# Routing done block by block inside the dense layer, and two expert tiles started before the list of rows is complete

## The chip, the cores and the metric

One core of a Trainium2 chip runs the whole program. The metric is the time of one execution on the device in microseconds; the median of several executions counts. TensorE (PE; PEld is its weight load), VectorE (DVE), ScalarE (ACT), GpSimd (POOL) and SyncE (SP) each run their own program and meet at semaphores. DMAs are issued here by SP and by GpSimd.

## What is computed

```python
# attention: 8 batches x 8 heads, 576 positions, 64 wide, 128 random features
phi(x): proj = x @ w_phi;  proj -= max|proj|;  return [exp(proj), exp(-proj)]
kv = phi(k).T @ v;  z = sum of phi(k);  out = (phi(q) @ kv) / (phi(q) @ z + 1e-6)
# x: 4608 rows of 512
h = x @ w_in            # 512 -> 2048
x2 = (h * cos(h)) @ w_out
# 8 experts, one for each row
logits = x2 @ w_gate + modality_bias[modality_id]
e = argmax(logits);  gate = softmax(logits)[e]
out[row] = gate * (relu(x2[row] @ w1[e]) @ w2[e])      # 512 -> 1024 -> 512
```

## The kernel before

There are three stages, each a `Block` of the program: an engine starts the next one when all engines have ended the one before.

Attention: 32 pairs of heads, in a software pipeline of steps (`pipeline`, L193). In one step TensorE projects the three chunks of a new pair (`project(c)`; q on one half of its rows, k on the other), turns the projections of the pair before (`transpose_q(c)`), sums its keys and values (`key_values(h)`) and forms numerators (`numerators(c)`, the tile `ps_num`); the order is written out at L362. ScalarE has its own written order of exponentials (`exp_k`, `exp_q`) and copies of the denominators. SP also loads one piece of the dense weights for each step; GpSimd splits it into a high and a low half.

Dense layer: nine blocks of 512 rows. In a block, 16 slices f of 128 columns: `hidden(i, f)` makes a slice of h in 12 matmuls, ScalarE and VectorE turn it into g = h cos h and split it, `outputs(i, f)` adds its share of the output in 12 matmuls. Meanwhile ScalarE and GpSimd split the weights of one expert a block, piece by piece (tile `e_split`, two buffers; SP loads a piece and stores the two halves to DRAM). The output rows of block i-1 are copied to `x2`, stored, and multiplied with the gate weights in slices 3 to 11 of block i; `choose(i)` (slice 12) finds each row's expert, `count(i)` (slice 13) counts rows for each expert within a partition. The last block's routing follows behind the last matmul, with nothing beside it.

Experts: one stretch of VectorE's program turns counts into a place for every row: it ranks all 4608 rows, and builds one-hot tables (`in_tile`, `of_tile`, `at_tile`, L1393 to L1398, with help from GpSimd), which 36 products of TensorE (L1242) turn into three lists for each tile: rows to fetch, rows to store, gates. The tiles of 128 rows are ordered by expert; an expert's tiles make a turn. Making the plan (L1411 to L1431) tells every engine which turn a tile belongs to. `tile_loop` (L1129) runs the tiles: GpSimd fetches the rows of tile t+2 with an indirect DMA (L1206); TensorE turns them (L1252), multiplies with w1 (`ps_hid`, L1276), with w2 for the tile before (`ps_out`, L1289), and turns the hidden values (L1300). SP loads the split weights of a turn, 8 MB in 8 parts, into one of two buffers (L1165), the third turn's when the first turn's last tile is done. At least one tile is given to expert 0.

Of the kernel before, what the change touches and what calls it, by code (L numbers as in the profile page):

```python
# [7 lines left out]
def attention_then_two_moe_layers(  # L8
# [13 lines left out]
    F32 = mybir.dt.float32  # L22
# [8 lines left out]
    DM, FF = w_in.shape  # L31
# [6 lines left out]
    P = 128  # L38
# [10 lines left out]
    SLOT_TILES = RT + NE - 1  # L49
# [5 lines left out]
    SKIP = 8192.0  # L55

    x_dram = nc.dram_tensor("x_transposed", (PAIRS_PER_BATCH, P, BATCH, SEQ), F32, kind="Internal").ap()
    x2_dram = nc.dram_tensor("x2_rows", (ROWS, DM), F32, kind="Internal").ap()
    ws_dram = nc.dram_tensor("expert_weights_split", (NE, P, PIECES, 2, 512), F32, kind="Internal").ap()

    w_in_v = w_in.rearrange("(p k) f -> p (k f)", k=KD)
    w_out_v = w_out.rearrange("(t p) d -> t p d", p=P)
    x_blocks = x_dram.rearrange("h p b s -> (h p) (b s)").rearrange("(p k) n -> p k n", k=KD)
    x2_blocks = x2_dram.rearrange("(i j p) d -> i p j d", j=BT, p=P)
# [11 lines left out]
    with ctx:  # L76
# [3 lines left out]
        def new_sem(name):  # L80
# [8 lines left out]
        N_COL, N_THR, N_KEY, N_ROW, N_ORG = 0, P, P + RT, P + RT + NE, P + 2 * RT + NE  # L89
        N_ALL = N_ORG + RT  # L90
        PER_ROW = (BT + RT) * NE
        room = persistent("room", [P, max(2 * SEQ + 4 * P, 4 * PER_ROW + P + N_ALL)], F32)

        less, chosen, cum, row_bias = (room[:, n * PER_ROW:(n + 1) * PER_ROW].rearrange("p (r e) -> p r e", e=NE)
                                       for n in range(4))
        earlier = room[:, 4 * PER_ROW:4 * PER_ROW + P]

        numbers = room[:, 4 * PER_ROW + P:4 * PER_ROW + P + N_ALL]  # L100
# [3 lines left out]
        row_id = numbers[:, N_ROW:N_ORG]  # L104
        token_id = numbers[:, N_ORG:N_ALL]


# [5 lines left out]
        small = place[:, QK + FEAT:QK + FEAT + 6 * TILES]  # L113
        w_raw = place[:, KD * BLK - 512:KD * BLK]
# [5 lines left out]
        dense_weights = ExitStack()  # L120
        win_s = dense_weights.enter_context(nc.sbuf_tensor("w_in_split", [P, FT, 2, 512], F32R))
        wout_s = dense_weights.enter_context(nc.sbuf_tensor("w_out_split", [P, FT, 2, 512], F32R))
        with ExitStack() as a:
# [82 lines left out]
            with nc.Block() as block:  # L206

                @block.sync
                def _(sp):
                    def load_constants():  # L210
                        for at in (0, DH):
                            sp.dma_start(phi[at:at + DH, :], w_phi).then_inc(phi_in, 16)
                        sp.dma_start(gate_w[:, :, :], w_gate.rearrange("(k p) e -> p k e", p=P)).then_inc(phi_in, 16)
# [24 lines left out]
                    sp.wait_ge(w_lo_done, PAIRS)  # L238
                    for s in range(2):
                        sp.wait_ge(xo_stored[s], 16 * (PAIRS // 2 - 1))  # L240
# [1267 lines left out]
```

## Time and profile before

| | us |
|---|---|
| median of 3 runs | 1815.35 |
| lowest, highest | 1815.33, 1817.62 |
| the profiled execution | 1817.52 |
| its span, first to last instruction | 1815.6 |
| TensorE busy in the span | 1740.6 |
| VectorE, ScalarE, GpSimd busy | 1146.5, 753.4, 416.5 |

In the profile a row of the timeline gives start and duration in us, the engine, the line of the kernel, the operation, the tile written and those read, and in brackets the idle time of the engine before it and what ended it. Runs of the same instruction are merged (x4). Matmuls overlap in the pipeline, so a row's duration is longer than its distance to the next one; distances between starts are the better measure. A wait for several semaphores is put down to the one that came last by the profile, which can be the wrong one. The span falls into attention (to about 427 us), the dense layer (431 to 1261), the routing, and 39 expert tiles.

### The profile page before, as it was taken

The page shows a single profiled execution, that of the slowest core. Times are in us where ns is not written, and L with a number is a line of the kernel's source. Part 1 is how long each engine was busy: PE and PEld are TensorE (multiplying, and loading weights), DVE is VectorE, ACT ScalarE, POOL GpSimd, SP SyncE. Part 2 cuts the span into 40 slices and gives each one's busy share as a digit, 9 for nine tenths or more (in the row PEclk, how much of TensorE's full clock was granted, in tenths as well). Part 3 has the DMA queues.
Part 4 walks back from the last instruction along what each step waited for, and adds up shares of the span by engine and source line. Part 5 has one row for each costly group of instructions (what it writes and reads, how often), then busy time and mean ns, then how long its engine had stood idle before and what let it go on. Part 6 is the DMA issues. An engine that isn't in the chain of part 4 may idle for free. (4 is left out here: it accounts for less than half of the span.)

```text
span 1815.6 us, 30175 instructions
## 1 busy us (share of the span) xinstructions
PE 1740.6 (96%) x9360; PEld 1441.5 (79%) x9361; DVE 1146.5 (63%) x1829; ACT 753.4 (41%) x1707; POOL 416.5 (23%) x544
## 2 busy tenths in 40 slices
PE   8999999996999999999999999998499999999997
PEld 7888888884888888888888888887478888888885
DVE  6888888885867777777777777765622222222222
ACT  6776777773444444444444444433011111111111
POOL 2222222222323232323232323100211212212111
PEclk9999999998999999999999999999699999999999
DMA  4434344432444444444444444300672115111510
GB/s 155 158 121 159 127 151 140 138 113 100 150 171 157 168 153 167 156 165 159 149 169 150 173 147 178 122 1 23 258 276 113 46 35 226 41 40 46 221 41 28
DMA packets 75947, 240.20 MB, mean 132 GB/s; under 512 B 9390, under 2 KB 9518, under 8 KB 70768
## 3 DMA queue, kind: packets, MB, share of 16 engines
q1 hardware_dynamic: 66928, 209.87, 32.4%
q0 software_dynamic: 8960, 29.63, 4.6%
q8 instruction: 27, 0.44, 0.1%
q14 instruction: 32, 0.26, 0.0%
HBM read 144.04 MB, written 96.21 MB: 132 GB/s over the span
## 5 line engine op out<-in xcount | busy, mean ns | idle before, releaser
L753 PE MATMUL ps_h<-x_hi,w_in_split 128*128 128x512 f32 x1152 | 384.5, 395 | 9.2 <-DVE x_lo L961 9.2
L766 PE MATMUL ps_y<-w_out_split,g_hi 128*128 128x512 f32 x1152 | 356.0, 390 | 5.5 <-DVE g_lo L975 5.2
L702 POOL TENSOR_TENSOR e_split<-e_split 128x512 fp32r<-128x512 f32 x128 | 165.4, 1292 | 475.4 <-ACT e_split L858 475.4
L753 PEld LDWEIGHTS ps_h<-x_hi,w_in_split 128*128 128x128 f32 x1152 | 217.7, 189 | 54.9 <-DVE x_lo L961 10.0
L766 PEld LDWEIGHTS ps_y<-w_out_split,g_hi 128*128 128x128 f32 x1152 | 215.7, 188 | 53.2 <-DVE g_lo L975 8.9
L852 ACT ACTIVATE angle<-angle,half_pi 128x512 f32<-128x512 f32 x144 | 104.5, 725 | 303.3 <-DVE angle L995 303.3
L753 PE MATMUL ps_h<-x_lo,w_in_split 128*128 128x512 f32 x576 | 225.7, 392 | 0.0
L766 PE MATMUL ps_y<-w_out_split,g_lo 128*128 128x512 f32 x576 | 224.7, 390 | 0.0
L1289 PE MATMUL ps_out<-w_sb,t_hi 128*128 x624 | 199.6, 401 | 1.8 <-DVE t_lo L1456 1.8
L1276 PE MATMUL ps_hid<-w_sb,r_hi 128*128 x624 | 176.1, 404 | 2.6 <-DVE r_lo L1436 1.8
L983 DVE TENSOR_SCALAR turns<-turns 128x512 f32<-128x512 f32 x144 | 73.5, 510 | 144.4 <-ACT turns L840 137.1
L338 PE MATMUL ps_kv<-vv,kp 128*128 128x128 f32 x1280 | 153.4, 276 | 0.0
L482 DVE RECIPROCAL rden<-rden 128x288 f32<-128x288 f32 x64 | 125.0, 1953 | 43.2 <-ACT rden L423 43.2
L338 PEld LDWEIGHTS ps_kv<-vv,kp 128*128 128x128 f32 x1280 | 148.0, 192 | 0.0
L840 ACT ACTIVATE turns<-ps_h 128x512 f32<-128x512 f32 x144 | 85.9, 597 | 132.8 <-PE ps_h L753 132.6
L1276 PEld LDWEIGHTS ps_hid<-w_sb,r_hi 128*128 128x128 f32 x624 | 115.7, 190 | 28.5 <-issue 3.2
L1451 DVE TENSOR_SCALAR place<-ps_out,gates 128x512 f32<-128x512 f32 x39 | 29.3, 751 | 171.4 <-PE ps_out L1289 171.4
L1289 PEld LDWEIGHTS ps_out<-w_sb,t_hi 128*128 128x128 f32 x624 | 114.4, 188 | 26.7 <-issue 2.0
L990 DVE SCALAR_TENSOR_TENSOR angle<-turns,angle 128x512 f32<-128x512 f32 x144 | 132.2, 918 | 4.9
L1444 DVE TENSOR_SCALAR place<-ps_hid 128x512 f32<-128x512 f32 x39 | 27.0, 692 | 170.0 <-PE ps_hid L1276 170.0
L409 ACT ACTIVATE kp<-ps_k,place 128x128 f32<-128x128 f32 x288 | 109.2, 379 | 49.8 <-DVE place L455 24.8
L1329 ACT ACTIVATE t_hi<-ps_t 128x512 fp32r<-128x512 f32 x78 | 42.4, 595 | 202.1 <-PE ps_t L1300 202.1
(179 smaller groups left out, 3026.5 us busy)
## 6 DMA issues: line engine op xcount, KB each, us to landing
expert_weights_split<-e_split SPq DMA_DIRECT2D x128, 512.0 KB, 2.6
w_sb<-expert_weights_split SPq DMA_DIRECT2D x40, 1024.0 KB, 6.2
e_split<-in_moe_w SPq DMA_DIRECT2D x128, 256.0 KB, 2.6
vv<-in_v_pad SPq DMA_DIRECT2D x32, 640.0 KB, 3.8
place<-in_qk_t SPq DMA_DIRECT2D x16, 576.0 KB, 5.9
qk<-in_qk_t SPq DMA_DIRECT2D x16, 576.0 KB, 6.0
x_transposed<-room POOLq DMA_DIRECT2D x32, 288.0 KB, 5.6
x_rows<-place SPq DMA_DIRECT2D x9, 1024.0 KB, 5.1
```

The costliest lines, as they stand in the source:

```text
L338: ins = nc.tensor.matmul(ps_kv[:, at:at + P], kp[mpar][:, (SPLIT - 1) * h + x, s, :], vv[mpar][:, SPLIT * h + x, :], start=(x == 0), stop= ...
L409: nc.scalar.activation(kp[p][:, at, 0, :], src, ACT.Exp, bias=k_neg[p][:, at:at + 1])
L482: nc.vector.reciprocal(rden[c][:, :], rden[c][:, :]).then_inc(rden_done, 1)
L702: nc.gpsimd.tensor_tensor(e_split[f % 2][:, 1, :], e_split[f % 2][:, 1, :].bitcast(F32), e_split[f % 2][:, 0, :].bitcast(F32), ALU.subtrac ...
L753: ins = nc.tensor.matmul(ps_h[bank(f)][:, :], w, x[:, c, :], start=(c == 0 and w is hi and x is x_hi[b]), stop=(c == KD - 1 and w is lo))
L766: ins = nc.tensor.matmul(ps_y[j][:, :], x, wout_s[:, f, s, :], start=(f == 0 and n == 0), stop=(f == FT - 1 and n == 2))
L840: nc.scalar.activation(turns[f % 2][:, :], ps_h[bank(f)][:, :], ACT.Copy, bias=ROUND, scale=1 / (2 * math.pi)).then_inc(scaled, 1)
L852: nc.scalar.activation(angle[f % 2][:, :], angle[f % 2][:, :], ACT.Sin, bias=half_pi[:, 0:1], scale=-1.0).then_inc(cos_done, 1)
L983: nc.vector.tensor_scalar(turns[b][:, :], turns[b][:, :], -ROUND, None, ALU.add).then_inc(turns_done, 1)
L990: nc.vector.scalar_tensor_tensor(angle[b][:, :], turns[b][:, :], -TWO_PI_LO, angle[b][:, :], ALU.mult, ALU.add).then_inc(rest_done, 1)
L1276: ins = nc.tensor.matmul(ps_hid[h][:, :], x[:, c, :], w(2 * c + h, s), start=(c == 0 and n == 0), stop=(c == KD - 1 and n == 2))
L1289: ins = nc.tensor.matmul(ps_out[:, :], x[:, c, :], w_down(W1P + c, s), start=(c == 0 and n == 0), stop=(c == KF - 1 and n == 2))
```

## The change

- `choose` and `count` work on one block at a time in small tiles. In slice 14 TensorE ranks the block's rows (`rank`: two products with a triangle of ones and with the running totals `tally`), in slice 15 VectorE turns ranks into cells of a table in DRAM (`place_rows`: cell = expert x 4608 + rank), and GpSimd scatters the block's row numbers there (`scatter`: four indirect DMAs of 128 numbers). The differences of the logits (`less`) are stored behind each row of x2, so that a row is 520 wide.
- The weights of expert 0 are loaded in the last dense block into the place of the dense input weights, a quarter after each four slices; for that the host lays `w_in` out in another order. Dense and expert weights share one tensor `w_all`.
- The last block's copies, transposes and gate products are written out anew: fp32 products with the gate weights, 16 of them, 8 columns wide.
- Behind the last dense block GpSimd reads the first two lists of expert 0 as they stand after eight blocks and fetches those rows. Tiles 0 and 1 are run on them, with static weights, while VectorE places the last block's rows and chooses the lists of the other tiles (`choose_lists`), GpSimd scatters and gathers the lists, and VectorE makes the plan between tile 0 and tile 1. A list that was not full is run again: `early` is the number of full early tiles.
- The gate is worked out for each tile from the fetched row (`weigh`), no longer for all rows at once. The one-hot tables and their products go.
- At the start three stores fill the table and the last rows of x2 with a number that no fetch takes, ahead of the load of the gate weights.
- In attention, TensorE's order and ScalarE's order within a step are changed.

```diff
                         for at in (0, DH):
                             sp.dma_start(phi[at:at + DH, :], w_phi).then_inc(phi_in, 16)
+                        sp.wait_ge(empty_made, 1)
+                        for h in range(2):
+                            sp.dma_start(table_fill[h], empty).then_inc(table_set, 16)
+                        sp.dma_start(x2_fill, empty[:, 0:FILL].unsqueeze(1).to_broadcast([P, BLK * WIDE // (P * FILL), FILL])
+                                     ).then_inc(table_set, 16)
                         sp.dma_start(gate_w[:, :, :], w_gate.rearrange("(k p) e -> p k e", p=P)).then_inc(phi_in, 16)
...
+                        key_values(0)
                         project(0)
+                        project(1)
                         transpose_q(0)
-                        key_values(0)
-                        project(1)
                         numerators(1)
...
                         exp_q(0)
-                        exp_k(now, 0)
                         denominators(1)
                         exp_q(1)
+                        exp_k(now, 0)
+                        exp_q(2)
                         exp_k(now, 1)
-                        exp_q(2)
                         denominators(0)
...
+                    def store_less(i):
+                        sp.wait_ge(routed4, ROUTE_STEPS * i + 3)
+                        sp.dma_start(less_blocks[i - 1, :, :, :], less).then_inc(less_stored, 16)
...
+                            if not split and f % (FT // KD) == FT // KD - 1:
+                                sp.wait_ge(h_done, FT * i + f + 1)
+                                for n in range(PARTS // KD):
+                                    load_part(sp, 0, ws_v[0], f // (FT // KD) * (PARTS // KD) + n)
+                            if f == PIECES - 2 and not first:
+                                store_less(i)
...
+                    def scatter(i):
+                        pool.wait_ge(cells_made, i)
+                        pool.sem_inc(scatter_started, 1)
+                        for j in range(BT):
+                            nc.gpsimd.indirect_dma_start(table_cells,
+                                                         bass.IndirectOffsetOnAxis(ap=cell_i[:, j:j + 1], axis=0),
+                                                         ids[:, j:j + 1], None, bounds_check=bound,
+                                                         oob_is_err=False).then_inc(scattered, 16)
...
+                    pool.wait_ge(h_done, FT * (NBLK - 1))
+                    for b in rows:
+                        nc.gpsimd.memset(b, 0.0).then_inc(late_cleared, 1)
+                    pool.wait_ge(scattered, 16 * BT * NBLK)
+                    for t in range(EARLY):
+                        pool.dma_start(early_f[:, t:t + 1], table_cells[t * P:(t + 1) * P, :]).then_inc(early_in, 16)
+                    pool.wait_ge(early_in, 16 * EARLY)
+                    nc.gpsimd.tensor_copy(fetch[:, 0:EARLY], early_f).then_inc(early_cast, 1)
+                    pool.wait_ge(early_cast, 1)
+                    pool.wait_ge(late_cleared, 2)
+                    pool.wait_ge(x2_stored, 16 * NBLK)
+                    pool.wait_ge(less_stored, 16 * NBLK)
+                    for t in range(EARLY):
+                        nc.gpsimd.indirect_dma_start(rows[t], None, x2_dram, ...).then_inc(fetched[t], 16)
...
+                    def rank(i):
+                        pe.wait_ge(counted_row, i)
+                        nc.tensor.matmul(ps_t[:, 0:NE], earlier, cum[:, BT, :], start=True, stop=False)
+                        nc.tensor.matmul(ps_t[:, 0:NE], ones[:, :], tally, start=False, stop=True).then_inc(ranked, 1)
...
+                    def place_rows(i):
+                        then = chain(i, CHOOSE_STEPS + COUNT_STEPS)
+                        dve.wait_ge(ranked, i)
+                        then(tt(first_cell, ps_t[:, 0:NE], cell_base, ALU.add))
+                        dve.sem_inc(placed, 1)
+                        then(tt(cell, cum[:, 0:BT, :], first_cell.unsqueeze(1).to_broadcast([P, BT, NE]), ALU.add))
+                        then(tt(cell, cell, chosen, ALU.mult))
+                        then(nc.vector.tensor_reduce(cell_f, cell, AX.X, ALU.add))
+                        dve.wait_ge(scattered, 16 * BT * i)
+                        then(cp(cell_i, cell_f))
+                        then(ts(ids, ids, float(BLK), None, ALU.add))
+                        then(tt(tally, tally, cum[:, BT, :], ALU.add))
+                        dve.sem_inc(cells_made, 1)
...
+                body(0, 0, None)
+                between()
+                body(1, 1, 0)
                 eng.wait_ge(plan_done, 1)
                 used = eng.value_load(plan[0:1, PLAN_TILES:PLAN_TILES + 1], min_val=RT, max_val=SLOT_TILES)
                 last = eng.value_load(plan[0:1, PLAN_LAST:PLAN_LAST + 1], min_val=RT - 1, max_val=SLOT_TILES - 1)
-                body(0, 0, None)
-                body(1, 1, 0)
...
+                    pool.wait_ge(cells_last, 1)
+                    for j in range(BT):
+                        nc.gpsimd.indirect_dma_start(table_cells, ...).then_inc(scattered, 16)
+                    pool.wait_ge(list_chosen, 1)
+                    pool.wait_ge(scattered, 16 * BT * (NBLK + 1))
+                    nc.gpsimd.indirect_dma_start(lists[:, :], None, table,
+                                                 bass.IndirectOffsetOnAxis(ap=list_i[:, 0:1], axis=0),
+                                                 bounds_check=last_list, oob_is_err=False).then_inc(listed, 16)
...
-                        if t is not None:
+                        first_after = isinstance(t, int) and t == EARLY - 1
+                        if first_after:
+                            turn_lists()
+                        elif t is not None:
                             transpose_rows(t + 1, 1 - odd)
...
+                        then(tt(full[:, :], counts[:, 0:1].to_broadcast([P, EARLY]), threshold[:, 1:1 + EARLY], ALU.is_ge))
+                        then(nc.vector.tensor_reduce(early[:, :], full[:, :], AX.X, ALU.add))
+                        then(ts(tiles[:, 0:1], tiles[:, 0:1], early[:, 0:1], float(EARLY), ALU.subtract, ALU.add))
...
+                    def make_slots():
+                        dve.wait_ge(list_turned, 1)
+                        then(nc.vector.memset(fetch[:, SLOT_TILES:SLOT_TILES + 2], int(EMPTY)))
+                        then(cp(fetch[:, EARLY:SLOT_TILES], ps_route[:, P + EARLY:P + SLOT_TILES]))
+                        dve.sem_inc(slots_done, 1)
+
+                    def weigh(t, odd):
+                        dve.wait_ge(likely_done, t + 1)
+                        nc.vector.tensor_reduce(total[odd][:, :], likely[odd][:, :], AX.X, ALU.add).then_inc(total_done, 1)
+                        dve.wait_ge(total_done, t + 1)
+                        ts(total[odd][:, :], total[odd][:, :], 1e-9, None, ALU.add).then_inc(guarded, 1)
+                        dve.wait_ge(guarded, t + 1)
+                        nc.vector.reciprocal(gate[:, odd:odd + 1], total[odd][:, :]).then_inc(gate_done, 1)
...
                     rows_low(0)
-                    tile_loop(dve, body)
+                    last_rows()
+                    choose_lists()
+                    weigh(0, 0)
+                    dve.wait_ge(x2_stored, 16 * (NBLK + 1))
+                    tile_loop(dve, body, between=make_plan)
```

## Rows read from the trace of the kernel before

**Rows 1.** The page, part 1: busy time of each engine, share, instructions.

```profile
PE 1740.6 (96%) x9360; PEld 1441.5 (79%) x9361; DVE 1146.5 (63%) x1829; ACT 753.4 (41%) x1707; POOL 416.5 (23%) x544
```

**Rows 2.** Stretches: length, busy us by engine, clock, DMA; dense block, before tile 0.

```profile
526.00:617.00 91.00, 91.00 (x413) 75.31 (x412) 70.39 (x118) 42.67 (x74) 25.81 (x20) 1.00 0.44 159
...
1306.00:1308.00 2.00, 1.12 (x4) 0.72 (x4) 0.49 (x2) 0.14 (x1) 0.55 (x1) 0.50 0.33 90
```

**Rows 3.** Timeline, from the last dense slice to the next program block.

```profile
1255.05 0.69 DVE L1003 TENSOR_TENSOR angle<-ps_h,angle 128x512 f32<-128x512 f32 x1 [0.19 <-ACT angle L852]
...
1260.28 0.39 PE L766 MATMUL ps_y<-w_out_split,g_lo 128*128 128x512 f32 x1
...
1273.83 0.77 DVE L928 TENSOR_TENSOR room<-room 128x8 f32<-128x8 f32 x4
...
1275.14 0.57 PE L1235 MATMUL ps_route<-room 128*128 128x8 f32 x2 [2.92 <-PEq L600]
1275.56 0.57 PE L1236 MATMUL ps_route<-room,ones 128*128 128x8 f32 x2
```

**Rows 4.** Timeline: first fetch, last operation of the plan, tiles 0 and 1.

```profile
1303.19 1.13 POOL L1206 DMA_INDIRECT place<-x_rows,fetch_now  x1 [0.96 <-POOL fetch_now L1203]
...
1306.20 0.32 DVE L1431 CAST plan<-turn_of_tile 128x43 int32<-128x43 f32 x1
...
1309.63 2.07 PE L1276 MATMUL ps_hid<-w_sb,r_hi 128*128 x4 [1.81 <-DVE r_lo L1436]
...
1320.79 1.20 PE L1276 MATMUL ps_hid<-w_sb,r_hi 128*128 x4 [0.77 <-DMA w_sb<-expert_weights_split]
```

**Rows 5.** Chain that ended last (start, length): tiles 2 and 38, all TensorE between.

```profile
1333.56 5.60 PE ps_hid L1276 x24
...
1783.92 5.60 PE ps_hid L1276 x24
```

**Rows 6.** Line L1206: duration in ns, minimum, median, maximum; time to landing.

```profile
L1206 POOL DMA_INDIRECT place<-x_rows,fetch_now x21: 1029/1049/1127, 1303.2 to 1787.0; - x21
...
DMA to landing us min/median/max: 3.3/3.5/7.5
```

**Rows 7.** Groups by line: stores of tiles; timeline of SP: the third turn's weights.

```profile
L1220 POOL DMA_INDIRECT out<-place,store_now x39 | 39.8, 1020 | 341.8 <-DVE place L1451 341.8
...
1345.38 0.86 SPq L1165 DMA_DIRECT2D w_sb<-expert_weights_split  x2
```

**Rows 8.** Timeline of TensorE in one step of attention.

```profile
212.88 2.20 PE L358 MATMUL ps_num<-eq,kvs 128*128 128x288 f32 x8 [0.17 <-ACT eq L393]
215.02 0.37 PE L312 MATMUL ps_q<-place,qk 64*128 64x128 f32 x1
...
215.23 0.27 PE L312 MATMUL ps_q<-place,qk 64*128 64x128 f32 x1
...
215.68 0.27 PE L312 MATMUL ps_q<-place,qk 64*128 64x128 f32 x1
...
215.89 0.55 PE L323 MATMUL ps_qT<-ident,pm 128*128 128x128 f32 x3
```

**Rows 9.** Timeline of the start; the page's DMA issues (KB each, us to landing).

```profile
2.64 0.59 SPq L213 DMA_DIRECT2D gate_w<-in_moe_w_gate  x1
...
5.59 0.55 PE L312 MATMUL ps_q<-place 64*128 64x128 f32 x1 [5.59 <-DMA gate_w<-in_moe_w_gate]
...
x_rows<-place SPq DMA_DIRECT2D x9, 1024.0 KB, 5.1
```

**Rows 10.** Timeline of GpSimd between attention and the dense layer.

```profile
427.19 0.54 POOL L281 DMA_DIRECT2D x_transposed<-room  x1 [11.02 <-DVE room L490]
...
431.20 0.89 POOL L668 IOTA turns<- 128x128 int32 x4 [3.48 <-POOLq L206]
```

**Rows 11.** Groups by line in attention (100:380); waits in a dense block (617:709).

```profile
L281 POOL DMA_DIRECT2D x_transposed<-room x23 | 13.3, 580 | 85.0 <-DVE room L490 85.0
...
DVE turns L983 <- ACT turns L840: 13.5, 13, 2.1
```

More of the change, by code:

```diff
@@ L30, in attention_then_two_moe_layers @@
     DH, FEAT = w_phi.shape
-    DM, FF = w_in.shape
+    FF, DM = w_out.shape
     ROWS = out.shape[0]
@@ L86, in attention_then_two_moe_layers, with part @@
         half_pi = persistent("half_pi", [P, 1], F32)
[L89 to L100, printed above, removed]
+        N_COL, N_THR, N_KEY, N_ROW = 0, P, P + RT, P + RT + NE
+        N_CELL, N_LIST, N_ALL = N_ROW + RT, N_ROW + RT + NE, N_ROW + RT + 2 * NE
+        room = persistent("room", [P, 2 * SEQ + 4 * P], F32)
+        used = [0]
+        def part(n):
+            used[0] += n
+            return room[:, used[0] - n:used[0]]
+        row_bias = part((BT + RT) * NE).rearrange("p (r e) -> p r e", e=NE)
+        earlier = part(P)
+        numbers = part(N_ALL)
+        less = part(BT * NE).rearrange("p (r e) -> p r e", e=NE)
+        chosen = part(BT * NE).rearrange("p (r e) -> p r e", e=NE)
+        cum = part((BT + 1) * NE).rearrange("p (r e) -> p r e", e=NE)
+        cell = part(BT * NE).rearrange("p (r e) -> p r e", e=NE)
+        tally = part(NE)
+        first_cell = part(NE)
+        cell_f = part(BT)
+        cell_i = part(BT).bitcast(I32)
+        ids = part(BT)
+        fetch = part(SLOT_TILES + 2).bitcast(I32)
+        early_f = part(EARLY)
         column = numbers[:, N_COL:N_THR]
@@ L499, in _ @@
                     pipeline(dve, step)
+        x_odd = ctx.enter_context(nc.sbuf_tensor("x_odd", [P, 2, KD, BLK], F32R))
+        late = x_odd[:, :, :, :].rearrange("p h k r -> p (h k r)").bitcast(F32)
+        rows = [late[:, n * WIDE:(n + 1) * WIDE] for n in range(2)]
         with ExitStack() as a:
@@ L895, in of, with chain @@
                         return bass.ds(BT * i + t, n)
-                    def choose(i, bank=ps_t):
-                        step = [0]
+                    def chain(i, after):
+                        step = [ROUTE_STEPS * i + after]
                         def then(ins):
@@ L904, in then, with choose @@
                             ins.then_inc(routed4, 1)
-                            dve.wait_ge(routed4, ROUTE_STEPS * i + step[0])
+                            dve.wait_ge(routed4, step[0])
+                        return then
+                    def choose(i, tail=False):
+                        then = chain(i, 0)
                         def wide(m):
@@ L1014, in body @@
                                     count(i)
+                                if f == TURN_AT + 4:
+                                    place_rows(i)
                         if not split:
@@ L1076, in attention_then_two_moe_layers @@
             plan = sb("plan", [P, PLAN_LAST + 1], I32)
-            fetch = sb("fetch", [P, SLOT_TILES + 2], I32)
-            store = sb("store", [P, SLOT_TILES], I32)
-            store_f = sb("store_f", [P, SLOT_TILES])
-            gates = sb("gates", [P, SLOT_TILES])
             fetch_now = sb("fetch_now", [P, 2], I32)
             store_now = sb("store_now", [P, 1], I32)
-            rows = [place[:, 0:DM], of_tile[:, :, :].rearrange("p r t -> p (r t)")[:, 0:DM]]
+            likely = [sb(f"likely{i}", [P, NE]) for i in range(2)]
+            total = [sb(f"total{i}", [P, 1]) for i in range(2)]
+            gate = sb("gate", [P, 2])
             r_hi = sb("r_hi", [P, KD, P], F32R)
@@ L1445, in body @@
                         if t is not None:
+                            if isinstance(t, int) and t == EARLY - 1:
+                                make_slots()
                             rows_low(t + 1)
```

494 lines of the change are left out of this document (279 added, 215 removed).

## The prediction, with its working

> **What bounds the kernel now.** I read the page's engine line first, then stretches, then the timeline between the dense layer and the expert tiles, then the chain that ended last. TensorE is busy 96% of the span [rows 1], and in a dense block all of it: 91.00 of 91 us [rows 2]. Expert tiles follow each other on TensorE alone, (1783.92 - 1333.56) / 36 = 12.51 us each, with every other engine waiting for it [rows 5]. So work taken off VectorE, ScalarE or GpSimd inside those stages is worth nothing, and work put on TensorE costs its full time. What is left is the stretch in which TensorE has little to do. Its last dense matmul ends at 1260.28 + 0.39 = 1260.67, which I call E. The choice for the last block ends at 1274.60 and the next program block starts at 1275.1, E+14.4 [rows 3]; VectorE's plan is ready at 1306.52; tiles 0 and 1 start at 1309.63 and 1320.79 [rows 4], tile 2 at 1333.56 = E+72.9 [rows 5]. From tile 2 on all is steady, so the change is worth what it takes off these 72.9 us, and what it adds elsewhere.
>
> **One more tile: +12.5.** Before, 39 tiles are stored, and the weights of the third turn are first issued at 1345.38 [rows 7], which waits for the last tile of the first turn, the second tile: expert 0 has two tiles, 129 to 256 rows. (The reference's inputs give it 227, of which 226 are in the first eight blocks.) The two early tiles see only those eight blocks. With 226 the first is full and the second is not, so `early` is 1 and `tiles[0]` = 2 - 1 + 2 = 3: the partly filled tile is run again from the complete list. The loop has 40 tiles, one more at 12.51.
>
> **From E to tile 2: -25.5.** I follow the slowest chain.
> - GpSimd's chain. g of the last slice ends at 1255.05 + 0.69, E-4.9; `place_rows` puts seven small VectorE operations of 0.77 / 4 = 0.2 us behind it [rows 3]: cells at E-3.5. Four indirect DMAs at 1.05 us each [rows 6] end at E+0.7; the last lands 3.5 after its issue [rows 6], E+3.1. Then two short list reads (0.6 and the same landing at most: E+6.8), a cast and the gap before an indirect issue (1.0: E+7.8), and two row fetches, the second landing at E+7.8+1.05+3.5 = E+12.4. No row shows a 4-byte scatter; I take the row fetch, the nearest. GpSimd seems to hold a block's end until its own DMA has landed: it issued at 427.19 and the next block began at 431.20, after 3.48 us put down to its queue [rows 10]. So the block begins at E+12.4.
> - The other chain to that point is the shorter routing: copy, transposes, copies, 16 small products and ten operations, 0.7+1.1+1.4+2.0 us and 16 products at 0.21 to 0.42 (0.42 is the pair's spacing at half clock [rows 3]): E+8.6 to E+11.9. It is late next if GpSimd is quicker.
> - In the block five products (2.1) come before tile 0's transposes; from landed rows to the first matmul took 1309.63 - 1303.19 - 3.5 = 2.9 [rows 4, 6]. Tile 0 starts at E+17.4, tile 1 11.2 later as before [rows 4], E+28.6. Under tile 0's products and the return of its low halves VectorE does `last_rows` and `choose_lists`, some 30 operations of 0.2 to 0.5, 7 us, and under tile 1 the plan; each would cost its own time if tile 0 ran at once.
> - Tile 1's 5.6 us end at E+34.2. Behind `turn_lists`, where TensorE now waits for the gathered list, its second product and transposes are queued (5.6+0.9, E+40.9); the list is issued near E+25 and is there by E+29, so that wait is nothing. `make_slots` follows tile 1's relu and the plan: E+35.6, the fetch of tile 2 is issued at E+36.8. SP, waiting for the plan, starts 8 MB of weights at the same moment, and landing is then nearer the 7.5 than the 3.3 of [rows 6]: 7.0, E+43.8. Transposes and splits, 2.2 more: E+46.0.
> - After such a wait the granted clock was 0.50, the lower of its two levels (1.2 GHz) [rows 2]. At that level the 5.60 us of a tile's first product [rows 5] would double; I put a quarter of this, 1.4, as the wait here is short. Tile 2 starts at E+47.4, 25.5 earlier. Ends: E+42 (landing 3.5, full clock) and E+60 (each of four chained DMAs at 7.5, low clock).
>
> **Attention, another order: -6.4.** A step lasts from 212.88 to the next `num`, 12.7 us, and TensorE stalls only 0.17 in it [rows 8]. But the first projection, on half of the rows, takes 0.21 where the others take 0.11 (215.02 to 215.23, then four in 0.45), and the change back takes 0.21 too (215.68 to 215.89). With two projection groups side by side one such pair of turns goes: 2 x 0.1 a step, 32 steps. TensorE's new first wait is `key_values(0)` on `exp_k(1)`, with `project` queued behind it; that exp (1.5 us) runs under the 2.1 us of `num`. Ends: +6 (the wait shows, 0.2 a step) and -13 (the 0.17 and other gaps go as well).
>
> **Ranks in the dense blocks: +3.6.** Eight times two products on the engine that is full. 0.42 each at half clock [rows 3], 0.21 at full, so 0.45 a block; ends +3 and +6. `choose`, `count` and `place_rows` lie in VectorE's waits, 13.5 us a block [rows 11]; `place_rows` needs 1.5, half of it beyond the wait at that slice and caught up in the next. If VectorE had none, 8 x 1.5. The scatters, 4.2 us a block of GpSimd, fall between the block's last piece and the next block's first; queued behind them are that piece's low half and its store. SP's `store_less` and its waits for hidden slices come when nothing due is behind them. I put 0.5 for all this.
>
> **The start: +3.5.** The first projection waits for the gate weights, issued at 2.64 and used at 5.59 [rows 9]. Three stores now stand ahead of them in SP's queue, the third of 1.06 MB. Low end three issues of 0.59, +1.8; high end a whole 1 MB transfer of 5.1 [rows 9] and a half more for its 520-byte pieces, +7. Transfers already run there, so nearer the middle.
>
> **Hidden at nothing:** per tile 0.2 us on ScalarE and 0.6 on VectorE for the gate, under 12.51 of TensorE [rows 5]; fetch rows 32 bytes longer; six iotas for five.
>
> **Sum.** -25.5 + 12.5 - 6.4 + 3.6 + 0.5 + 3.5 = -11.8. The profiled execution took 1817.5, its span and 1.9 around it; that gives 1805.7. The median of the runs shown is 2.2 lower, 1815.35: about 1804.
>
> **The rivals.**
> - A longer GpSimd chain takes the place of the one-hot tables. For it: five dependent DMAs, and landings of 5 to 7.5 beside weight loads [rows 6]; against: only the last is beside them. Tile 2 at E+58 instead of E+47.4: 1814, no change.
> - Everything short: fetch at 3.5, full clock (-5), the attention gaps go (-5), start +2 (-1.5): 1792. For it: the order in attention is rewritten on two engines at once; against: TensorE shows only 0.17 us of named wait a step.
> - Slower: the scatters are stretched by VectorE. The cost decides at the next block's second slice, whose weight piece can only be loaded once the first has been stored. VectorE is busy 70.39 of 91 us in a block [rows 2]; if GpSimd could issue only in the rest, 4.2 us become 18, 14 late, of which GpSimd's wait absorbs some 4 a piece and the double buffer as much again; a stall of 3 us in seven blocks makes 1825. Against: a GpSimd DMA issue took 0.58 in attention, with VectorE busier still, and 0.54 when VectorE had stopped [rows 10, 11]. The Trainium skill ("SBUF - State Buffer", section "SBUF: two separate sides") speaks for it: while certain VectorE operations hold the port shared with GpSimd, GpSimd cannot write descriptors, and a 0.62 us DMA took 3.1. By that figure, an estimate, four issues would be 10 us late a block; the rows here show 0.04.
> - The early tiles not run as said, or 39 tiles: then 1791, but the count of rows leaves no room for it (2 in 100, within the short case).
>
> **How the numbers follow.** Forecast (1797 to 1811.5) 0.53; everything short (under 1797) 0.19; long chain (1811.5 to 1819) 0.17; slower (beyond 1819) 0.11. Forecast's own range 1797 to 1811.5; reaching into the cases beside it until 2 in 10 are left out: 1791 to 1817. A measurement of this kernel tells about 0.2%, 3.6 us, from no change. Faster 0.72, same 0.17, slower 0.11.
>
> **What would show it.** 40 stores of `out`; the third turn's weights issued after the third tile. Tile 0 near 17 us, tile 1 near 29 and tile 2 near 47 us after the last dense matmul. Attention steps of 12.5. Dense blocks longer by 0.45. First projection near 9. A tile 2 that waits for something else than its fetch, weight pieces that ScalarE waits for in the dense blocks, or a `num` that waits longer than 0.2 would make the prediction wrong.

## The result, and the profile after

| | before | after |
|---|---|---|
| median, us | 1816.48 | 1831.68 |
| lowest, highest of four | 1815.33, 1819.3 | 1829.65, 1835.41 |
| the profiled execution, its span | 1817.52, 1815.6 | 1835.41, 1833.8 |

The changed kernel takes 1.0084 of the time of before, 95% interval 1.0072 to 1.0097: 15 us slower. The forecast was 1804 with a range from 1791 to 1817, so the sign was wrong and the time lies above the range. Four marks cut both spans into the same five stretches (us; "last dense" is the end of the last dense product, E of the prediction):

| stretch | before | after | difference | forecast |
|---|---|---|---|---|
| start to the first projection | 5.6 | 16.4 | +10.8 | +3.5 |
| to the first dense product | 427.1 | 415.6 | -11.5 | -6.4 |
| to the last dense product | 828.0 | 858.3 | +30.3 | +4.1 |
| to tile 2 | 72.7 | 54.3 | -18.3 | -25.5 |
| tile 2 to the end | 482.3 | 489.2 | +6.9 | +12.5 |
| sum | 1815.6 | 1833.8 | +18.2 | -11.8 |

(The 72.7 goes to the first product of tile 2 in the timeline; the 72.9 of the prediction was read from the chain that ended last.) No line is as forecast, and most of the loss is in the dense layer, where the forecast saw almost nothing. The engine line beside [rows 1] hides it: TensorE was busy a little less long, though it has a tile more to do.

```profile
PE 1737.4 (95%) x9407; PEld 1453.5 (79%) x9408; DVE 1163.7 (63%) x1994; ACT 759.5 (41%) x1749; POOL 456.0 (25%) x584
```

Stretches of the dense layer, columns as in [rows 2]. There TensorE was busy for all 91 us. Now single stretches have holes, and the mean granted clock is below 1 in the same stretches.

```profile
526.00:617.00 91.00, 91.00 (x414) 75.35 (x413) 70.72 (x122) 42.66 (x74) 25.85 (x20) 1.00 0.45 160
...
708.00:799.00 91.00, 88.68 (x395) 72.90 (x395) 69.13 (x119) 40.46 (x71) 28.84 (x23) 0.98 0.45 153
799.00:890.00 91.00, 82.84 (x364) 67.63 (x363) 63.75 (x102) 37.80 (x66) 27.22 (x22) 0.94 0.51 144
```

The start: SP's queue, the first product, and the DMA issues of the first 22 us (KB each, us to landing), to be held against [rows 9]. The gate weights, 16 KB, land after 11.8 us behind a 1 MB store that lands after 12.3; the first product names them as what it waited for.

```profile
2.65 1.06 SPq L250 DMA_DIRECT2D rows_of_expert<-place  x2
3.75 0.65 SPq L251 DMA_DIRECT2D x_rows<-place  x1
4.44 1.70 SPq L253 DMA_DIRECT2D gate_w<-in_moe_w_gate  x1
...
16.39 0.55 PE L354 MATMUL ps_q<-place 64*128 64x128 f32 x1 [16.39 <-DMA gate_w<-in_moe_w_gate]
...
x_rows<-place SPq DMA_DIRECT2D x1, 1040.0 KB, 12.3
...
gate_w<-in_moe_w_gate SPq DMA_DIRECT2D x1, 16.0 KB, 11.8
```

The largest hole, at 837 us, in the timelines of GpSimd, SP, ScalarE and TensorE. The four scatters are issued from 808.81 on, 1.3 us apart. The piece of expert weights loaded at 809.80 and the one stored at 815.17 are in flight with them. That store lands 13.4 us after its issue, and SP can load the next piece only then, at 828.76. ScalarE stands 8.71 us waiting for that piece, with the rest of the slice queued behind it, and TensorE stands 7.41 us until 837.00.

```profile
808.81 0.99 POOL L780 DMA_INDIRECT rows_of_expert<-room  x1 [2.31 <-DVEq L1083]
...
809.80 0.35 SPq L698 DMA_DIRECT2D e_split<-in_moe_w  x1
...
815.17 0.33 SPq L674 DMA_DIRECT2D expert_weights_split<-e_split  x1
828.76 0.35 SPq L698 DMA_DIRECT2D e_split<-in_moe_w  x1
...
832.17 0.63 ACT L984 ACTIVATE e_split<-e_split 128x512 fp32r<-128x512 f32 x1 [8.71 <-DMA e_split<-in_moe_w]
...
837.00 1.22 PE L879 MATMUL ps_y<-weights,g_hi 128*128 128x512 f32 x2 [7.41 <-DVE g_lo L1130]
```

The line of the scatter, all eight blocks: ns of an issue (minimum, median, maximum), and us to the landing. Issuing costs what the forecast put down, 1.05; for the landing it had put 3.5.

```profile
L780 POOL DMA_INDIRECT rows_of_expert<-room x32: 975/986/1240, 618.4 to 1291.1; - x32
DMA to landing us min/median/max: 2.2/4.7/14.4
```

The loads of expert weights beside them, in the kernel before (L633) and in the changed one (L698): the medians are alike, the longest landing has doubled.

```profile
L633 SPq DMA_DIRECT2D e_split<-in_moe_w x92: 339/354/363, 625.5 to 1146.4; - x92
DMA to landing us min/median/max: 2.3/2.6/4.0
...
L698 SPq DMA_DIRECT2D e_split<-in_moe_w x92: 339/354/362, 630.8 to 1174.5; - x92
DMA to landing us min/median/max: 2.3/2.7/8.7
```

From the last dense product, 1289.94 + 0.40 = 1290.34, to tile 2: TensorE and GpSimd, to be held against [rows 3, 4].

```profile
1289.94 0.40 PE L879 MATMUL ps_y<-weights,g_lo 128*128 128x512 f32 x1
...
1310.19 0.57 PE L1378 MATMUL ps_route<-room 128*128 128x8 f32 x2 [12.48 <-PEq L660]
...
1314.91 2.05 PE L1419 MATMUL ps_hid<-weights,r_hi 128*128 128x512 f32 x4 [1.50 <-DVE r_lo L1588]
...
1325.18 1.16 PE L1419 MATMUL ps_hid<-weights,r_hi 128*128 128x512 f32 x4
...
1340.87 1.11 PE L1393 MATMUL ps_r<-ident,x_odd 128*128 128x128 f32 x4 [3.50 <-DMA x_odd<-x_rows,fetch_now]
1344.65 0.79 PE L1419 MATMUL ps_hid<-weights,r_hi 128*128 x1 [2.67 <-DMA weights<-expert_weights_split]
...
1287.25 0.97 POOL L780 DMA_INDIRECT rows_of_expert<-room  x1 [85.77 <-DVEq L1083]
...
1299.15 1.17 POOL L804 DMA_DIRECT2D room<-rows_of_expert  x2 [6.05 <-DMA rows_of_expert<-room]
1302.33 0.19 POOL L806 CAST room<-room 128x2 int32<-128x2 f32 x1 [2.02 <-DMA room<-rows_of_expert]
1303.38 1.09 POOL L813 DMA_INDIRECT x_odd<-x_rows,room  x1 [0.86 <-POOL room L806]
1304.77 1.02 POOL L813 DMA_INDIRECT x_odd<-x_rows,room  x1 [0.31 <-issue]
...
1333.61 1.05 POOL L1351 DMA_INDIRECT x_odd<-x_rows,fetch_now  x1 [0.86 <-POOL fetch_now L1348]
```

The last bracket on TensorE, 2.67 us before tile 2, names the weights. They are not what it waited for: 2.66 to 2.69 us stand there in every run with this routing that waited for the fetch just before, and in three of them (`e4_no_cells`, `e5_cells_apart`, `e7_place_earlier`) no releaser is named.

The tiles, from the line of the stores and the chain that ended last. There are 40 of them, as forecast. But they follow each other every (1807.94 - 1550.12) / 21 = 12.28 us, where [rows 5] gave 12.51; nothing in the forecast said that.

```profile
L1365 POOL DMA_INDIRECT out<-place,store_now x40: 1007/1029/1037, 1344.9 to 1824.0; - x40
...
1550.12 5.50 PE ps_out L1435 x24
...
1807.94 5.51 PE ps_out L1435 x24
```

### The profile page after: what moved, and what is told of

Read it like the earlier page. It is cut to its first block and busy times, and to the rows that moved or that the text cites. A ratio compares the mean times of both kernels' runs of the same rounds, so it can differ in the third digit from the quotient of the medians.

```text
span 1833.8 us, 30629 instructions
## 1 busy us (share of the span) xinstructions
PE 1737.4 (95%) x9407; PEld 1453.5 (79%) x9408; DVE 1163.7 (63%) x1994; ACT 759.5 (41%) x1749; POOL 456.0 (25%) x584
## 5 line engine op out<-in xcount | busy, mean ns | idle before, releaser
L879 PE MATMUL ps_y<-weights,g_hi 128*128 128x512 f32 x1152 | 362.1, 396 | 21.9 <-DVE g_lo L1130 21.9
L879 PEld LDWEIGHTS ps_y<-weights,g_hi 128*128 128x128 f32 x1152 | 218.6, 191 | 73.0 <-DVE g_lo L1130 27.7
L879 PE MATMUL ps_y<-weights,g_lo 128*128 128x512 f32 x576 | 228.1, 396 | 0.0
L866 PE MATMUL ps_h<-x_hi,weights 128*128 128x512 f32 x640 | 214.2, 396 | 9.2 <-DVE x_lo L1116 9.2
L1435 PE MATMUL ps_out<-weights,t_hi 128*128 (+1 forms) x640 | 201.7, 396 | 2.0 <-DVE t_lo L1617 2.0
L866 PE MATMUL ps_h<-x_odd,weights 128*128 128x512 f32 x768 | 187.7, 393 | 0.0
L1419 PE MATMUL ps_hid<-weights,r_hi 128*128 (+1 forms) x640 | 179.0, 402 | 4.3 <-DMA weights<-expert_weights_split 2.7
L866 PEld LDWEIGHTS ps_h<-x_odd,weights 128*128 128x128 f32 x768 | 142.7, 188 | 29.2
L866 PEld LDWEIGHTS ps_h<-x_hi,weights 128*128 128x128 f32 x640 | 121.3, 189 | 35.0 <-DVE x_lo L1116 9.6
L1419 PEld LDWEIGHTS ps_hid<-weights,r_hi 128*128 128x128 f32 x640 | 119.9, 193 | 28.6 <-issue 5.3
L1435 PE MATMUL ps_out<-weights,t_lo 128*128 (+1 forms) x320 | 125.4, 392 | 0.0
```

The source lines that it names most:

```text
L866: ins = nc.tensor.matmul(ps_h[bank(f)][:, :], w, x[:, c, :], start=(c == 0 and w is hi and x is x_hi[b]), stop=(c == KD - 1 and w is lo))
L879: ins = nc.tensor.matmul(ps_y[j][:, :], x, wout_s[:, f, s, :], start=(f == 0 and n == 0), stop=(f == FT - 1 and n == 2))
L1419: ins = nc.tensor.matmul(ps_hid[h][:, :], x[:, c, :], w(2 * c + h, s), start=(c == 0 and n == 0), stop=(c == KD - 1 and n == 2))
L1435: ins = nc.tensor.matmul(ps_out[:, :], x[:, c, :], w_down(W1P + c, s), start=(c == 0 and n == 0), stop=(c == KF - 1 and n == 2))
```

## The experiments

"Block" below is the distance between the first products of two successive dense blocks in the trace, blocks counted from 0. The interval behind a ratio to the kernel before is the 95% interval.

**Attention order alone.** The two edits of the diff in attention, put into the kernel before, and nothing else.

> The kernel before with the new order of TensorE and ScalarE in attention and nothing else. Theory (from the period of two steps side by side, 12.71 us before and 12.32 after): each of 32 steps loses one pair of turns between half and whole rows (0.2 us) and the wait of num for the last exponential (0.17), so attention gets 11 to 12 us shorter: about 1804. Rival (the prediction's step): only the pair of turns goes, 6.4 us, about 1809. A third: the gain was due to the later start that let loads run ahead; then nothing here, 1815.

1805.8 us against 1816.67, ratio 0.9942 (0.9926 to 0.9959). Two numerators one step apart in TensorE's timeline give the period, 221.57 - 209.25 = 12.32, against the 12.7 of the prediction:

```profile
209.25 2.20 PE L358 MATMUL ps_num<-eq,kvs 128*128 128x288 f32 x8
...
221.57 2.20 PE L358 MATMUL ps_num<-eq,room 128*128 128x288 f32 x8
```

The stretch to the first dense product is 416.0, in the changed kernel 415.6. The 0.4 us by which a step is shorter are both parts, the pair of turns and the wait before the numerator, which has no bracket any more.

**The place of the stationary operands.** In the kernel before:

```diff
+            pad = sb("pad", [P, 8])
             r_hi = sb("r_hi", [P, KD, P], F32R)
```

> The kernel before with 32 unused bytes in front of r_hi, which moves r_hi, r_lo, t_hi and t_lo (TensorE's stationary operands in the expert tiles) by 32 bytes. After the change the tiles follow each other every 12.28 us, before every 12.51; the products are the same, and the only difference found is where these operands start: before at a multiple of 64 bytes while the weights start 32 past one, after both 32 past one. Theory (place): 12.28 here too, 37 tiles x 0.23 = 8.7 us less, about 1806.5. Rival (something else of the change, as the static first tiles or the order of the loads): 12.51, 1815.

1807.12 against 1816.67, ratio 0.9950 (0.9934 to 0.9967). The chain that ended last: (1766.77 - 1717.68) / 4 = 12.27 us a tile.

```profile
1717.68 5.50 PE ps_out L1290 x24
...
1766.77 5.50 PE ps_out L1290 x24
```

32 unused bytes in front of these operands are worth 9.5 us of the whole kernel.

**The gate weights first.** In the changed kernel:

```diff
+                        sp.dma_start(gate_w[:, :, :], ...).then_inc(phi_in, 16)
                         sp.wait_ge(empty_made, 1)
                         for h in range(2):
                             sp.dma_start(table_fill[h], empty).then_inc(table_set, 16)
...
-                        sp.dma_start(gate_w[:, :, :], ...).then_inc(phi_in, 16)
```

> The changed kernel with the load of the gate weights ahead of the three fill stores instead of behind them. The first projection came at 16.39 us, before at 5.59. Theory (order in the queue: the gate weights' landing of 11.8 us is the third store's): first projection near 6, and up to 10 us off the total, about 1822. Rival (the 1 MB store holds up the next loads all the same): the first projection is early, but the second or third step waits for qk or v, and the total gains 2 to 4 us only, about 1828.

1828.47, ratio 1.0067 (1.0044 to 1.0089). That is 3.2 less than the changed kernel by the medians, but the intervals of the two ratios overlap; in the profiled executions the first dense product came at 428.0 instead of 432.0. It is the rival's size, not the theory's. The first projection comes at 5.31, and then the first sums of keys and values wait for v, whose loads took 12.0 us beside the fill:

```profile
17.27 4.61 PE L380 MATMUL ps_kv<-vv,kp 128*128 128x128 f32 x20 [5.31 <-DMA vv<-in_v_pad]
```

So the order in the queue was only the first thing in the way; the 1 MB itself is the second.

**No cells.** In the changed kernel, in `place_rows`:

```diff
-                        then(cp(cell_i, cell_f))
+                        then(ts(cell_i, cell_f, float(NE * ROWS), None, ALU.add))
```

> The changed kernel with the cells of the dense blocks moved out of bounds, so that the four scatters of a block are issued as before but write nothing (the row numbers of the first eight blocks are left out of the table, and their rows out of the expert tiles' lists). In the changed kernel blocks 1 to 7 lose up to 10 us each, 22 in all, in TensorE's wait for g_lo behind a late piece of expert weights. Theory (the 512 writes of 4 bytes slow the loads and stores that share the DMA engines with them, 8.7 us for a load that takes 2.7): the stalls go, blocks of about 92.3 us (the 0.5 of the ranks stays), total 1807 to 1812. Rival (GpSimd is late with its half of the pieces because it issues four DMAs in 5.2 us): stalls as in the changed kernel, 1830.

1811.72, ratio 0.9971 (0.9961 to 0.9981), 20 us less than the changed kernel. 18.9 of them are the dense layer, 858.3 to 839.4; the rest lies mostly behind it. The kernel leaves the rows of the first eight blocks out of the lists, but still runs 40 tiles. The scatters are issued as before and most stalls behind them are gone: it is not GpSimd's time. Blocks 1 to 7 are 91.79, 91.77, 96.27, 91.77, 96.11, 91.77, 91.79. Blocks 3 and 5 keep a stall, and VectorE's timeline shows where: after placing the rows it stands 3.52 us for nothing that the profile shows, before the first slice of a new turn of its loop (two blocks make a turn).

```profile
710.62 0.17 DVE L1082 TENSOR_TENSOR room<-room 128x8 f32<-128x8 f32 x1
714.30 0.43 DVE L1138 TENSOR_SCALAR turns<-turns 128x512 f32<-128x512 f32 x1 [3.52 <-issue]
```

**Cells 64 bytes apart, and cells of 64 bytes.** Which property of the writes is it? The first kernel multiplies the cell by 16 and scatters to a table of its own; the second writes 16 words a row.

```diff
+    far = nc.dram_tensor("cells_apart", (NE * ROWS * 16, 1), F32, kind="Internal").ap()
...
-                        nc.gpsimd.indirect_dma_start(table_cells, ...
+                        nc.gpsimd.indirect_dma_start(far, ...
...
-                        then(cp(cell_i, cell_f))
+                        then(ts(cell_i, cell_f, 16.0, None, ALU.mult))
```

```diff
+    wide = nc.dram_tensor("cells_wide", (NE * ROWS, 16), F32, kind="Internal").ap()
...
-                        nc.gpsimd.indirect_dma_start(table_cells, ..., ids[:, j:j + 1], ...
+                        nc.gpsimd.indirect_dma_start(wide, ..., ones[:, 0:16], ...
```

> The changed kernel with the dense blocks' row numbers scattered to a second table in which neighbouring cells lie 64 bytes apart (the lists are still read from the first table, so the rows of the first eight blocks are left out of them). Without any writes the total was 1811.7, with them 1831.7; the four scatters of a block landed in 4.7 us in the middle and 14.4 at most. Theory (many 4-byte writes into the same few lines, since consecutive rows of an expert get consecutive cells, go one after the other): apart they land in 2.5 to 3.5 us and the total is 1812 to 1817. Rival (a 4-byte write is slow wherever it goes): landings and total as in the changed kernel, 1828 to 1834.

> The changed kernel with 64 bytes written for each row instead of 4, to a second table with cells of 64 bytes (what is written is a constant, and the rows of the first eight blocks are left out of the lists). Theory (a write smaller than a line is slow because the line has to be fetched first): 64 bytes land in 2.5 us and the total is near the 1811.7 of no writes. Rival (what counts is that neighbours share a line, or that a scatter has 128 pieces): as the run with 4-byte cells 64 bytes apart.

1811.29 (ratio 0.9970, 0.9957 to 0.9982) and 1811.73 (0.9973, 0.9964 to 0.9983), both as with no writes at all. Both leave the same rows out of the lists as the run before. The scatter's line in the first, to be read beside the 4.7 and 14.4 of the changed kernel (in the second it is 2.1, 2.2 and 4.5):

```profile
L782 POOL DMA_INDIRECT cells_apart<-room x32: 977/989/1236, 618.9 to 1272.3; - x32
DMA to landing us min/median/max: 2.2/2.3/4.5
```

The same 4-byte writes cost nothing that shows when no two of them are neighbours. The size of a write alone is not the cause, and "a line has to be fetched first" falls too, since it would hold for cells apart. One difference is left in both: they write to a table of their own, and no run wrote neighbouring cells to such a table.

**Placing one slice earlier,** on top of no cells:

```diff
-                                if f == TURN_AT + 4:
+                                if f == TURN_AT + 3:
                                     place_rows(i)
```

> The changed kernel with the dense cells out of bounds (nothing written, the rows of the first eight blocks left out of the lists), and the placing of rows on VectorE in slice 14 instead of slice 15. Without writes two blocks were still 4.4 us longer than the others (96.27 and 96.11 against 91.77), the first ones of a turn of VectorE's loop, where it idles 3.5 us for nothing that the profile shows. Theory (the 2.5 us of placing stand right before that pause, and the two together exceed what TensorE has in hand): these blocks fall to 91.8 to 92.5, about 8 us less, and the scatter in the last block starts 5 us earlier, 0 to 3 us: 1801 to 1804. Rival (the pause alone makes the stall): 1811.

1799.2, ratio 0.9908 (0.9892 to 0.9925), 12.5 less than without this edit. Blocks 3 and 5 fall to 92.44 and 92.38, the dense layer from 839.4 to 832.9, and tile 0 starts 16.6 us after the last dense product instead of 20.9. These two make 10.8; the stretches ahead of the dense layer, which the edit does not touch, were 3.5 shorter in this profiled execution.

**Mended.** The changed kernel, complete: the gate weights first and the three fills when attention has loaded its last pair (`if mid and not load: fill()`); a block's scatters one by one behind the pieces 2, 5, 8 and 11 of the next block; rows placed in slice 14.

> The changed kernel, whole, with three edits: the fill stores behind the last load of attention instead of ahead of the gate weights; the four scatters of a block issued one at a time behind the pieces 2, 5, 8 and 11 of the next block; rows placed in slice 14. Theory: the start gives back 10 us, the pause at VectorE's loop 8, the earlier scatter up to 3, and a single scatter of 4 us per third slice is absorbed by the two buffers of pieces, 10 to 15 of the 20 us: 1831.7 - 33 = about 1797. Rival (a write delays the piece beside it wherever it is, so stalls of 2 us remain in most blocks): 1805 to 1812.

1792.81, ratio to before 0.9871 (0.9854 to 0.9887). First projection at 5.15, blocks 1 to 7 91.77 to 92.61, dense layer 832.1, 4.1 above the 828.0 of before, the size of eight ranks. The scatters still land late, and it hardly matters any more:

```profile
L783 POOL DMA_INDIRECT rows_of_expert<-room x36: 979/994/1144, 532.6 to 1250.9; - x36
DMA to landing us min/median/max: 2.8/3.9/7.2
```

**What the routing itself brings.** The kernel before with the new order of attention and the 32 bytes:

> The kernel before with the new order in attention and the 32 bytes in front of r_hi, and nothing of the new routing. Theory (the two act in different stages, so they add): 1816.4 - 10.9 - 9.3 = 1796. With the mended changed kernel at 1792.8 this says what the new routing brings once its side effects are taken away: 3 us. Rival (the two gains share something, the clock for example): 1800 to 1805, and the routing would be worth 8 to 12.

1796.16, ratio 0.9884 (0.9868 to 0.9901), as the sum of the two says. The mended kernel has both as well, so the whole new routing, freed of its side effects, is worth about 3 us by the medians, and the intervals of the two ratios overlap: a gain is not shown.

**All operands at multiples of 64 bytes,** in the mended kernel:

```diff
         half_pi = persistent("half_pi", [P, 1], F32)
+        to_64 = persistent("to_64", [P, 8], F32)
```

> The mended changed kernel with 32 unused bytes behind half_pi, so that the weights and TensorE's stationary operands (r_hi, t_hi, x_hi, g_hi) all start at multiples of 64 bytes; before, weights started 32 past one and r_hi at one. Theory A (what costs 3% is that the two operands differ in their place within 64 bytes): expert tiles stay at 12.28 and dense slices at 5.44, total 1792.8. Theory B (a stationary operand that starts at a multiple of 64 is slower by itself): tiles of 12.51, 38 x 0.23, 1801.5. Theory C (a start 32 past costs something too, in both): tiles shorter than 12.28 and slices shorter than 5.44, below 1785.

1793.82, ratio 0.9875 (0.9859 to 0.9892), tiles 12.27 apart: theory A. In the three layouts that were run, tiles are slower only where the two operands start at different places within 64 bytes; weights at a multiple with the stationary operand 32 past one was not run.

**Weights after the rows of tile 2,** in the mended kernel, on SP:

```diff
                     sp.wait_ge(plan_done, 1)
...
+                    sp.wait_ge(fetched[0], 32)
                     turns = from_plan(PLAN_TURNS, 1, NE)
```

> The mended changed kernel in which SP starts the second turn's weights (8 MB) when the rows of tile 2 have landed, instead of at the same moment as their fetch. In the changed kernel that fetch landed 7.3 us after its issue (1333.61 to 1340.87), and behind the wait TensorE ran at a granted clock of 0.50 to 0.65, 2.9 us lost. Theory (the 8 MB crowd the fetch): it lands in 3.5 us, tile 2 starts 3.5 to 4 us earlier (45.5 us after the last dense matmul instead of 49.4), the clock falls for less; the weights' first half, 4 MB at some 400 GB/s, is there before tile 3 asks for it: 1792.8 - 4 to 6 = 1787 to 1789. Rival (the start of the weights is late then for tile 3): tile 2 earlier, tile 3 not, 1792 to 1794.

1790.82, ratio to before 0.9852 (0.9836 to 0.9869), 2 us less than mended and the lowest median of all. It lies between what theory and rival gave, and its interval overlaps that of the mended kernel. From tile 1 to tile 2 it is 15.6 us, in the mended kernel 19.6. Tile 3 follows after 15.1 instead of 13.7, but that is not shown to be the edit's doing: the run before this one, with SP's order as in the mended kernel, has 14.9 there. The clock still falls to 0.50 behind the shorter wait:

```profile
1296.00:1300.00 4.00, 1.37 (x13) 1.13 (x11) 1.89 (x6) 1.67 (x4) 0.51 (x2) 0.94 0.46 102
1300.00:1304.00 4.00, 3.61 (x9) 2.85 (x10) 1.03 (x2) 0.00 (x0) 2.27 (x3) 0.50 0.98 393
```

## Why the prediction was wrong, point by point

**The dense layer, forecast +4.1, measured +30.3.** This decided the sign. The ranks were about right: a block without a stall takes 91.77 to 91.79 in the kernels with ranks, and 91.28 in the kernel before (its shortest; blocks 1 to 7 took 91.28 to 92.32), 0.5 each, 4 in all (forecast 3.6). The step that failed is "I put 0.5 for all this". It priced the scatters as GpSimd's time and asked what is queued behind them on GpSimd. It never asked what their writes do to the transfers beside them. Taking the writes of neighbours away gives back 858.3 - 839.8 = 18.5. The sign of being wrong that the prediction named came with it: ScalarE waited 27.1 us, in 12 waits, for weight pieces, and not at all in the kernel before. The second half of the same step, that `place_rows` is "caught up in the next" slice, failed at the turn of VectorE's loop: a pause stood in the trace of before at the same place and hardly reached TensorE, and with the placing right in front of it TensorE had to wait. Moving the placing gives back 839.4 - 832.9 = 6.5. With the ranks that makes 29 of the 30.3. VectorE's row in the trace of before, which could have been read in time:

```profile
709.38 0.43 DVE L983 TENSOR_SCALAR turns<-turns 128x512 f32<-128x512 f32 x1 [2.57 <-issue]
```

**The slower rival had the place and the size, and the wrong mechanism.** It named stalls of 3 us in seven blocks, 1825, and the late weight piece as what decides, and that happened: blocks 2 to 7 are 2.6, 4.3, 11.2, 4.2, 4.1 and 1.2 us longer than the 91.78 of a block without stalls, 27.5 in all, VectorE's pause included. But the issues were not stretched: 0.975 to 1.24 us with VectorE as busy as before. The Trainium skill ("SBUF — State Buffer", section "SBUF: two separate sides") has GpSimd unable to write descriptors while certain VectorE operations hold the shared port; no run here shows that. The Trainium skill ("DMA: Bandwidth & Descriptors", section "Back-pressure in remote DMA") says that stalled writes hold the other queues of their DMA engine too. It speaks of transfers between cores; the trace here fits it, with loads of expert weights at a median of 2.7 us that took up to 8.7 and stores up to 13.4, but no run shows that it is the same mechanism. At a chance of 0.11 the rival lay outside the range, because the evidence against it (issue times) spoke against the mechanism only and was taken as evidence against the price.

**The start, +3.5, measured +10.8.** The high end, 7, took a 1 MB transfer at its landing in the dense layer, 5.1 [rows 9]. At the start it took 12.3, beside loads of 2 MB that are in flight at the same moment. The size was wrong, and so was the picture of a load that only stands behind three stores: with the small load first, the first dense product came 4.0 us earlier in the trace, and moving the 1 MB away as well brought it another 4.8 (mended: 423.2, first projection at 5.15 and no wait for v).

**Attention, -6.4, measured -11.5.** The mechanism was right and the lower end of -13 was nearer: the wait of 0.17 before the numerator goes along with the pair of turns. Shown alone by its own run, -10.9.

**To tile 2, -25.5, measured -18.3.** GpSimd's chain carried it, as said. The cells were started at E-3.1 (forecast E-3.5), but the lists could be read at E+8.8, not E+3.1: the scatter of neighbours landed late here too. Block start at E+19.9 against E+12.4, tile 0 at E+24.6 against 17.4, tile 1 at E+34.8 against 28.6. From there the forecast holds: slots at E+41.8, fetch of tile 2 issued at E+43.3, landing 1340.87 - 1333.61 = 7.3 (forecast 7.0) beside the weights, tile 2 at E+54.3, 3.8 after the landing (3.6). Of the 6.9 us of miss, 5.7 are the landing of the scatter. From the first row fetch's issue, at E+13.0, to the block's start it was 6.8 us, forecast 4.6; the steps beside it were a little quicker. The clock behind that wait was put at 1.4; in the stretches 1340 to 1352 it was granted at 0.50 (the lower level) to 0.65 (part of the stretch at either level), and tile 3 followed after 15.2 instead of 12.3, 2.9.

```profile
1344.00:1348.00 4.00, 3.35 (x8) 2.68 (x9) 1.57 (x5) 0.00 (x0) 1.74 (x3) 0.50 1.02 354
```

**One more tile, +12.5, measured +6.9 for the stretch.** The tile is there, 40 stores, at 12.28; the clock adds 2.9; and 37 distances shorter by 0.23 take 8.6 away, 6.6 together. That gain of 8.6 is luck: `r_hi` and `t_hi` had started at a multiple of 64 bytes with weights 32 past one, and the new list of tensors happens to put both 32 past. By the run with the 32 bytes, the change would have been slower by a further 9 without it.

**What stays open.** Which unit makes writes to neighbouring cells land late and hold up the transfers beside them, whether the table itself has a part in it, and why one block lost 11 us and others 1 to 4; no run varied the order of the rows. What VectorE does in its pause at the loop's turn. Why a difference of 32 bytes between two operands costs 2% of a tile.

## What to carry to other kernels

Price a new small DMA three times: its issue, its landing, and what it does to the landings of the transfers beside it; if a buffer's reload waits for one of those, the price is paid there, on another engine, many microseconds later. Ids that are scattered by rank go to neighbouring cells by construction: space the cells or the DMAs (the first was not run in a complete kernel, the second is the mended one). Look for slack that a kernel already uses (a pause with no named cause that nobody waits for) before putting work in front of it. And when a matrix product of one form takes a little longer in one stage than in another, look at where its operands start before anything else.

## What the runs showed of the hardware that was not expected

- Indirect DMAs of 128 writes of 4 bytes to neighbouring DRAM cells, four behind each other, landed in 4.7 us in the middle and 14.4 at most, and loads beside them took up to 8.7 us (4.0 in the kernel before). With the cells 64 bytes apart, or with 64 bytes each, they landed in 2.2 to 2.3 in the middle and 4.5 at most, and the kernel took no longer than with no writes at all.
- 24 products of 128x128 by 512 columns took 5.60 us where the stationary operand started at a multiple of 64 bytes and the moving one 32 past one, and 5.50 (some 5.46 to 5.51) where both started at a multiple or both 32 past.
- VectorE paused 2.4 to 3.5 us at the turn of its loop over dense blocks, in the kernel before and in those with the change.
